# Head order in a pair's fourth tile, w3 w_out turned by half tiles, the later bias loads behind the barrier, and the first expert's tokens turned in the bilinear stage

**Trace summary.** One profiled execution on the slowest core, in us unless ns is written; L12 is line 12 of the kernel. 1 busy time (PEld: TensorE's weight loads), 2 busy tenths in 40 slices (PEclk: granted clock), 3 DMA queues, 4 the chain that ended last, 5 costly groups with the idle time before them and its releaser, 6 DMA issues. The chain is left out here.

```text
span 976.4 us, 19583 instructions
## 1 busy us (share of the span) xinstructions
PE 932.0 (95%) x7064; PEld 752.2 (77%) x7065; DVE 458.9 (47%) x1078; ACT 450.8 (46%) x891; POOL 304.5 (31%) x359
## 2 busy tenths in 40 slices
PE   4999999999999998999999999999699999999996
PEld 1555676666666667999999999998487887788874
DVE  6888567878787785501111111124645115511133
ACT  6667457777777774312121212124245225522243
POOL 0000067777777775202020202021222222222221
PEclk8999999999999999999999999999799999999998
DMA  6743642634526322100000000040464216511110
GB/s 204 225 156 116 192 111 70 181 88 128 144 67 177 80 58 87 44 34 1 33 0 32 0 32 0 31 174 22 150 269 161 96 33 206 200 53 43 43 34 26
DMA packets 109829, 92.87 MB, mean 95 GB/s; under 512 B 66685, under 2 KB 84223, under 8 KB 109760
## 3 DMA queue, kind: packets, MB, share of 16 engines
q1 hardware_dynamic: 106240, 81.19, 27.2%
q0 software_dynamic: 3520, 10.75, 3.2%
HBM read 71.58 MB, written 21.12 MB: 95 GB/s over the span
## 5 line engine op out<-in xcount | busy, mean ns | idle before, releaser
L1215 PE MATMUL psS<-mid,big 128*128 128x384 f32 x1152 | 201.3, 334 | 2.2 <-ACT big L962 1.9
L1215 PEld LDWEIGHTS psS<-mid,big 128*128 128x128 f32 x1152 | 199.6, 188 | 2.6 <-DVE mid L1029 2.0
L496 POOL TENSOR_TENSOR prob<-t,rinv 128x576 f32<-128x576 f32 x128 | 144.1, 1147 | 183.5 <-DVE rinv L615 183.5
L946 POOL TENSOR_TENSOR hlo<-prod,hhi 128x384 fp32r<-128x384 f32 x48 | 49.2, 1024 | 235.9 <-ACT hhi L979 235.9
L525 ACT ACTIVATE t<-t,tmin 128x576 f32<-128x576 f32 x144 | 110.0, 767 | 5.7 <-DVE tmin L592 5.7
L592 DVE CUSTOM_DVE_ANT_1 t<-psS,bias_t 128x576 f32<-128x576 f32 x144 | 104.4, 762 | 8.7 <-PE psS L668 7.4
L1447 DVE TENSOR_TENSOR htl<-psTO,hth 128x512 fp32r<-128x512 f32 x42 | 29.0, 691 | 145.4 <-ACT hth L1400 145.4
L1042 DVE TENSOR_TENSOR prod<-left,psS 128x384 f32<-128x384 f32 x48 | 26.6, 554 | 149.1 <-PE psS L1215 148.2
L668 PE MATMUL psS<-k,q 64*128 64x288 f32 x512 | 81.1, 435 | 0.9 <-ACT k L518 0.7
L727 PE MATMUL psTO<-pt,vraw 128*64 128x320 f32 (+1 forms) x512 | 79.3, 421 | 0.6 <-ACT xT L540 0.6
L979 ACT ACTIVATE hhi<-prod 128x384 fp32r<-128x384 f32 x48 | 25.2, 525 | 108.3 <-DVE prod L1042 108.3
(11 more groups left out here) (214 smaller groups left out, 1768.5 us busy)
## 6 DMA issues: line engine op xcount, KB each, us to landing
xT<-in_moe_w SPq DMA_DIRECT2D x56, 512.0 KB, 5.8
bias_scratch<-bias_t SPq DMA_DIRECT2D x12, 886.5 KB, 4.6
qraw<-in_q SPq DMA_DIRECT2D x64, 128.0 KB, 2.4
bias_t<-bias_scratch SPq DMA_DIRECT2D x16, 288.0 KB, 3.4
x_scratch<-x SPq DMA_DIRECT2D x18, 256.0 KB, 2.0
kraw<-in_k SPq DMA_DIRECT2D x32, 128.0 KB, 2.3
vraw<-in_v SPq DMA_DIRECT2D x32, 128.0 KB, 2.2
bias_t<-bias_scratch SPq DMA_DIRECT2D x16, 256.0 KB, 3.8
```

The lines of the kernel that those rows point to most:

```text
L496: pool.tensor_tensor(prob[:, w, e * S:(e + 1) * S], t[:, w, e, :], rinv[:, w, e:e + 1].broadcast_to([P, S]), ALU.mult).then_inc(normed, 1)
L946: pool.tensor_tensor(hlo[:, f, :], prod[:, f % 2, :], hhi[:, f, :].bitcast(F32), ALU.subtract).then_inc(h_lo, 1)
L1215: end = pe.matmul(o, w[:, i, k, f * P:(f + 1) * P], x[:, k, :], start=(z == 0), stop=(z == len(ops) - 1))
```

**Timings so far.**

| | us |
|---|---|
| median of 3 runs | 975.92 (975.5 to 977.7) |
| profiled execution, its own time | 978.27 |
| its span | 976.4 |
| TensorE matmul busy | 932.0 (95%) |
| VectorE busy | 458.9 (47%) |
| ScalarE busy | 450.8 (46%) |
| GpSimd busy | 304.5 (31%) |

**Reference program.**

```python
# attention: B, H, S, D = 4, 8, 576, 64; hidden 32
x = (np.log1p(np.abs(rel)) / np.log1p(np.maximum(pos[:, None], 1.0)))[..., None]
bias = np.maximum(x @ w1 + b1, 0.0) @ w2
scores = q @ k.T / np.sqrt(D) + bias
attn = exp(scores - max) / (sum + 1e-9);  x = attn @ v          # rows: 2304 tokens x 512
# bilinear: d_model 512, d_ff 1024
x = (((x @ moe_w1) * (x @ moe_w2)) @ moe_w3) @ moe_w_out
# experts: E = 8, d_ff 1024
logits = x @ w_gate;  e_idx = argmax(logits);  gate_w = softmax(logits)[e_idx]
eom = sigmoid(x @ w_output_gate)
out[mask] = gate_w * eom[e] * (np.maximum(x[mask] @ w1[e], 0.0) @ w2[e])
```

**Modification.** Five things change.

- In the fourth query tile of a pair (qt 3) the second head's bias, exponential and scores come first. TensorE turns q and k of the next pair's first head before the scores of the fifth tile instead of behind them, and in the third tile VectorE takes the sums after its bias addition.
- w3 w_out is turned by halves of 64 rows, two tiles at a time in four rounds, the first of them and the turns of the first q and k ahead of the barrier. The gate products take the gate weights as the stationary side, in two passes that write four row groups of one bank, and a product with ones adds the four groups up. They stand in the first pair.
- The first bias tile is loaded in the bias stage; the four later ones are loaded behind the barrier as before. The staging tile of the bias rows no longer lies over the first tile's room.
- The first expert's tokens are turned, and its block numbers read, at the end of the bilinear stage, ahead of the barrier.
- ScalarE makes one small activation on a zero tile at the start, before it waits for its tables of inputs, and the distance table is loaded first.

```diff
+    FIRST = (P - 1) // (CR * RR)
     WR = 4
     LAG = 6
 
     HI_AT = {2: (0, 1), 3: (2, 3), 4: (4, 5), 5: (6, 7)}
     LO_AT = {3: (0,), 4: (1,), 5: (2,), 6: (3,), 7: (4, 5), 8: (6, 7)}
 
-    room, at = a.bias_t[:, :, :, :].rearrange("p e t n -> p (e t n)"), 0
-    parts = []
-    for n in (2 * CR * BW, S, NR, NR):
-        parts.append(room[:, at:at + n])
-        at += n
-    stage, dist, inv, slope = parts
-    stage = stage.rearrange("p (k j w) -> p k j w", k=2, j=CR)
+
+    room = [a.bias_t[:, e, 1:QT, :].rearrange("p t n -> p (t n)") for e in range(2)]
+    stage = [x[:, 0:CR * BW].rearrange("p (j w) -> p j w", j=CR) for x in room]
+    inv, slope = (room[0][:, CR * BW + i * NR:CR * BW + (i + 1) * NR] for i in range(2))
+    dist, warm = sb("dist", [P, S], F32), sb("warm", [P, 1], F32)
     w1c, b1c, b1n = sb("w1c", [P, 1], F32), sb("b1c", [P, 1], F32), sb("b1n", [P, 1], F32)
     w2c, w2n = sb("w2c", [P, H], F32), sb("w2n", [P, U], F32)
     shift = sb("shift", [P, 1], F32)
...
@@ -142,9 +142,9 @@
             def by_row(x, n):
 
                 return bass.AP(x.tensor, 0, [[0, G], [n, U], [1, n]])
+            sp.dma_start(dist[:, :], a.dist).then_inc(tab_in, 16)
             sp.dma_start(inv[:, :], a.inv).then_inc(slope_in, 16)
             sp.dma_start(w1c[:, :], by_row(a.w1, 1)).then_inc(slope_in, 16)
-            sp.dma_start(dist[:, :], a.dist).then_inc(tab_in, 16)
             sp.dma_start(b1c[:, :], by_row(a.b1, 1)).then_inc(tab_in, 16)
             sp.dma_start(w2c[:, :], by_row(a.w2, H)).then_inc(w2_in, 16)
...
@@ -167,11 +167,17 @@
                     load_qk(sp, a, 0, 0, 0)
                 if c == WR // 2 + 1:
                     load_v(sp, a, 0, 0, 0)
+                if c == FIRST + 2:
+                    for k in range(2):
+                        sp.wait_ge(stored[k], 16 * ((FIRST - k) // 2 + 1))
+                    load_bias(sp, a, 0, 0)
 
         @block.gpsimd
         def _(pool):
+            pool.memset(warm[:, :], 0.0).then_inc(warm_zero, 1)
             pool.memset(w2n[:, :], 0.0).then_inc(w2_zero, 1)
             pool.memset(shift[:, :], 0.0).then_inc(w2_zero, 1)
+            pool.memset(a.gates[:, :, 2 * NE:U], 0.0).then_inc(a.g_in, 16)
             pool.memset(a.kraw[:, :, 4, :], 0.0).then_inc(q_zero, 1)
             pool.memset(a.vraw[:, :, QT - 1, :, :], 0.0).then_inc(q_zero, 1)
...
@@ -337,6 +346,44 @@
                     turn_w3(turned_at(step))
 
 
+            pe.wait_ge(a.qk_in[0], 16 * QK_LOADS)
+            pe.wait_ge(staged, NM)
+            for e in range(2):
+                turn_qk(pe, a, 0, e, e).then_inc(a.prep_tr, 1)
+            pe.wait_ge(w3_lo, 2 * KF)
+            pe.wait_ge(a.w3o_raw, 2)
+            turn_w3o(pe, a, 0).then_inc(a.g2_tr, 1)
+
+
+def turn_halves(pe, a, upper, lower, z, raw, halves=(0, 1)):
+
+    for half, bank in enumerate((upper, lower)):
+        if half in halves:
+            rows = slice(half * D, (half + 1) * D)
+            last = pe.transpose(bank[:, z[half] * D:(z[half] + 1) * D], raw[rows], a.ident[rows, rows])
+    return last
+
+
+def turn_qk(pe, a, par, e, room):
+
+    banks = a.psS[:, room, 0:512], a.psS[:, room, 512:1024]
+    for t in range(4):
+        turn_halves(pe, a, *banks, (t, t), a.qraw[:, par, e * 4 + t, :, :].rearrange("p w d -> p (w d)"))
+    turn_halves(pe, a, *banks, (4, 4), a.qraw[:, par, 8, :, :].rearrange("p w d -> p (w d)"), (e,))
+    for t in range(2):
+        turn_halves(pe, a, *banks, (5 + t, 5 + t + e), a.kraw[:, par, e * 2 + t, :])
+    return turn_halves(pe, a, *banks, (7, 5), a.kraw[:, par, 4, :], (e,))
+
+
+def turn_w3o(pe, a, r):
+
+    w3o_raw = a.xT[:, 0:KF * DM].rearrange("p (t n) -> p t n", t=KF)
+    for k in range(KD):
+        for z in range(2):
+            last = turn_halves(pe, a, a.psTO[:, r % 2 * 2, :], a.psTO[:, r % 2 * 2 + 1, :], (k * 2 + z,) * 2, w3o_raw[:, 2 * r + z, k * P:(k + 1) * P])
+    return last
+
+
 def load_qk(sp, a, b, c, par):
 
...
@@ -392,8 +439,11 @@
     SLOTS = FULL + 2
     pt = sb("pt", [P, 2, SLOTS, S], F32)
 
-    w3ot = pt[:, 1, :, :].rearrange("p s n -> p (s n)")[:, 0:KF * DM].rearrange("p (t n) -> p t n", t=KF)
-    w3o_raw = a.xT[:, 0:KF * DM].rearrange("p (t n) -> p t n", t=KF)
+
+    flat = pt[:, 1, :, :].rearrange("p s n -> p (s n)")
+    w3ot, quarters = flat[:, 0:KD * DF].rearrange("p (k m) -> p k m", k=KD), flat[:, KD * DF:KD * DF + DF]
+    w3ot_h = w3ot.rearrange("p k (t h i) -> p k t h i", h=2, i=D)
+    add_up = sb("add_up", [P, 2 * NE], F32)
     rsum, rinv = sb("rsum", [P, 2, 2], F32), sb("rinv", [P, 2, 2], F32)
     psS, xT = a.psS, a.xT
     qraw, kraw, vraw, qk_in, v_in = a.qraw, a.kraw, a.vraw, a.qk_in, a.v_in
...
@@ -423,6 +474,15 @@
     def units(qt):
 
         return 2 if qt < QT - 1 else 1
+
+    def heads(qt):
+
+
+        return range(units(qt)) if qt != 3 else (1, 0)
+
+    def place(qt, e):
+
+        return tuple(heads(qt)).index(e) + 1
 
     def later(n, par, qt, k):
 
@@ -456,7 +516,7 @@
...
@@ -518,10 +578,8 @@
                 act.activation(k4[:, par, e, e:3, 0, :], up[:, 5:8 - e, :], ACT.Copy).then_inc(qk_up, 1)
 
             def exp(n, par, qt, e):
-                if e == units(qt):
-                    return
                 w = (par + qt) % 2
-                act.wait_ge(biased, n * 2 * QT + 2 * qt + e + 1)
...
@@ -543,30 +601,31 @@
                 for qt in range(QT):
                     keep(n, par, qt)
                     if qt < QT - 2 or not last:
-                        exp(*later(n, par, qt, 2), 0)
-                    if qt == 2 and not last:
-                        prep_up(n + 1, 1 - par, 1)
-                    if qt < QT - 2 or not last:
-                        exp(*later(n, par, qt, 2), 1)
-                    if qt == 1 and not last:
-                        prep_up(n + 1, 1 - par, 0)
+                        nxt = later(n, par, qt, 2)
+                        for i, e in enumerate(heads(nxt[2])):
+                            exp(*nxt, e)
+                            if i == 0 and qt in (1, 2) and not last:
+                                prep_up(n + 1, 1 - par, qt - 1)
+                    if first and qt < 3:
+                        act.wait_ge(g2_mm, qt + 1)
+                        to = quarters[:, qt * 512:(qt + 1) * 512] if qt < 2 else a.g2raw[:, :]
+                        act.activation(to, psO[:, 0:512 if qt < 2 else KF * 2 * NE], ACT.Copy).then_inc(g2_ok, 1)
                     if qt in DONE and not (first and qt == 2):
                         out(n - DONE[qt][0], DONE[qt][1])
-            def turned_w3o(mt):
-                act.wait_ge(g2_tr, mt + 1)
-                act.activation(w3ot[:, mt, :], a.psTO[:, mt % 2, :], ACT.Copy).then_inc(g2_even, 1)
+
+            def turned_w3o(r):
+                act.wait_ge(g2_tr, r + 1)
+                act.activation(w3ot_h[:, :, 2 * r:2 * r + 2, 0, :], a.psTO[:, r % 2 * 2, :].rearrange("p (k t i) -> p k t i", k=KD, t=2), ACT.Copy).then_inc(g2_up, 1)
             for e in range(2):
                 prep_up(0, 0, e, room=e)
             turned_w3o(0)
+            turned_w3o(1)
+            for e in range(2):
+                exp(0, 0, 0, e)
             turned_w3o(2)
             for e in range(2):
-                exp(0, 0, 0, e)
-            turned_w3o(4)
-            for e in range(2):
                 exp(0, 0, 1, e)
-            turned_w3o(6)
-            act.wait_ge(g2_mm, 1)
-            act.activation(a.g2raw[:, :], psO[:, 0:KF * 2 * NE], ACT.Copy).then_inc(g2_ok, 1)
+            turned_w3o(3)
             run_pairs(act, pair)
             out(PAIRS - 1, 1)
...
@@ -580,10 +639,8 @@
                 dve.tensor_copy(k4[:, par, e, 0:2 + e, 1, :], low[:, 5:7 + e, :]).then_inc(qk_low, 1)
 
             def add_bias(n, par, qt, e, first=False):
-                if e == units(qt):
-                    return
-                w, u = (par + qt) % 2, n * 2 * QT + 2 * qt + e
-                if e == 0 and n % B == 0:
+                w, u = (par + qt) % 2, n * 2 * QT + 2 * qt + place(qt, e) - 1
+                if n % B == 0:
...
@@ -617,49 +674,40 @@
             def pair(n, par, first=False, last=False):
                 for qt in range(QT):
                     more, most = qt < QT - 1 or not last, qt < QT - 2 or not last
-                    if more:
+                    if more and qt != 2:
                         sums(*later(n, par, qt, 1))
                     if most:
-                        add_bias(*later(n, par, qt, 2), 0)
-                        add_bias(*later(n, par, qt, 2), 1)
+                        nxt = later(n, par, qt, 2)
+                        for e in heads(nxt[2]):
+                            add_bias(*nxt, e)
+                    if qt == 2:
+
+                        sums(*later(n, par, qt, 1))
                     keep(n, par, qt)
                     if qt in (1, 2) and not last:
                         prep_low(n + 1, 1 - par, qt - 1)
-            def turned_w3o(mt):
-                dve.wait_ge(g2_tr, mt + 1)
```

(176 more changed lines are left out.)

**Effect.** Run time stayed within half a per cent, down by 0.21%.

| | kernel before | changed kernel |
|---|---|---|
| first comparison, median | 976.71 us (19 runs) | 974.79 us (19 runs) |
| ratio to before | | 0.9979 (0.997 to 0.9988) |
| second comparison, another chip | 977.62 us (22 runs) | 974.97 us (11 runs), ratio 0.9961 (0.9945 to 0.9976) |
| all runs with a known clock | 977.57 us, mean clock 0.9846 (57) | 974.87 us, mean clock 0.9822 (30) |

The change makes the kernel 1.9 us faster in the first comparison and 2.7 us over all runs, not 5.7 us. Of the distance between the 970.2 us forecast and the first median, 0.8 us is not the change's at all: the forecast started from 975.92 us, the median of three runs of the kernel before, and 19 runs gave 976.71. The profiled executions differ by more, 976.4 and 971.5 us of span.

A forecast was written before the change was run, and what follows sets the result against it. TensorE was taken as packed in the bilinear stretch, its products untouched, but mostly waiting between the stages. Terms: 4 + 2 - 0.3 = 5.7 us off 975.9, so 970.2 us, between 965.5 and 974.5.

The forecast's parts named there:

- the prologue: Between bias and attention stage: first turn of probabilities near 119.5, 8 us earlier, less 4 us for gate products, 4 us net.
- the experts' start: Where the experts start: early turn puts the barrier behind gather and turn, VectorE splits weights later, a loss of 0.3 us.
- the pairs: In each head pair: second preparation's 0.2 us wait goes, 3.3 us in all, against perhaps 0.1 us a pair; 2 us net.
- the 4 given back: Gate products and their sum, now behind the first turns: two passes of 1.05 us and a sum of 1.9 us, 4 us.
- 17 us in which TensorE mostly waits: Between the stages, from the last w3 w_out split at 110.33 to the first turn of probabilities at 127.55.
- The strongest way to the other side: VectorE's later sums delay GpSimd, TensorE waits 0.5 us more in each of 16 pairs, plus 1 us at experts: 981.

**Why the prediction was wrong.**

**The main cause.** The prediction was 970.2 us, 5.7 us below the kernel before, within 965.5 to 974.5; the medians came out at 974.8 and 975.0, and over all runs the gain was 2.7 us. Two steps failed. The first is the one that tests bear out: the prediction counted the gate products, moved into the first pair, as the only cost of the earlier start, and put a wait for the second pair's q and k at nothing. TensorE stood 2.64 and 1.5 us for them in the two traces of the changed kernel, and with these loads issued in the bias stage the kernel took 970.31 us beside 977.80 of the kernel before, 4.6 us below the changed kernel's median.

The second is the clock, for which the prediction had no term. The 30 runs of the changed kernel had a mean granted clock of 0.9822, against 0.9846 in 57 runs of the kernel before. Over all runs of six kernels 0.001 of clock goes with 0.6 us; read at 0.985 the changed kernel is 4.4 us faster (977.5 against 973.1 us), and the lower clock stands for the 1.5 us that are missing from the mean. This split is a fit and no experiment, and the two steps overlap in it: taking the wait away raised the mean clock to 0.9853 too. Its 4.4 us are 1.3 us short of the 5.7; in the traces, the prologue gave 0.8 us less than forecast and the experts' start cost 0.4 us more, while the pairs gave 0.3 us more, so 0.9 us of it has a place.

**Where the clock goes.** In the trace of the changed kernel the wait for q and k ends at 125.67, and right behind it the windows view shows the granted clock at 0.51, the lower of its two levels (1.2 GHz):

```profile
118.00:126.00 8.00, 5.04 (x70) 2.86 (x72) 4.82 (x15) 4.46 (x10) 4.50 (x4) 1.00 0.66 139
126.40:129.60 3.20, 3.20 (x42) 2.22 (x41) 2.22 (x7) 2.66 (x7) 0.61 (x1) 0.51 0.59 134
372.20:375.40 3.20, 3.20 (x12) 3.20 (x12) 2.93 (x3) 0.00 (x0) 3.12 (x9) 0.51 0.78 226
```

The Trainium skill, "TensorE: Matmul & The Clock Gate", section "What's actually happening", says that the array's clock has only these two levels and follows how busy TensorE has been; the trace agrees as far as it shows the lower level behind a wait. But this stretch is not what sets the two kernels apart. The kernel before runs at the lower level between the stages as well; in its second trace TensorE's records leave no gap from 118 us up to that stretch. Its first and its second trace, from 100 to 135 us, and then the second one more closely:

```profile
100.00:135.00 35.00, 31.98 (x304) 25.45 (x302) 19.36 (x52) 15.14 (x35) 7.44 (x7) 0.90 0.56 158
100.00:135.00 35.00, 31.28 (x313) 24.54 (x302) 20.55 (x56) 15.55 (x38) 9.53 (x9) 0.95 0.57 157
125.70:129.10 3.40, 3.40 (x38) 2.66 (x34) 1.24 (x4) 2.21 (x5) 0.52 (x2) 0.50 0.54 131
```

The changed kernel has 0.95 and 0.91 in the same window, no less than the 0.90 and 0.95 of the kernel before; only with q and k loaded early is it 1.00. What is lower in every trace with the new prologue lies later, in one of two places. The last row of the first block above is the first place: in the first products of the bilinear layer, behind an idle time of 1.91 us that the kernel before has too, a half clock was seen in three traces of five with the new prologue (314.03 to 314.08 us from the first bilinear product to the gather), and in none of the three with the old one (313.04 to 313.08 us). The second place is the experts' start. The window from 675 to 705 us in the first trace of the kernel before, in the first and in the second trace of the changed kernel:

```profile
675.00:705.00 30.00, 21.85 (x98) 17.51 (x97) 21.68 (x51) 9.34 (x13) 5.32 (x6) 0.83 0.29 101
675.00:705.00 30.00, 20.14 (x94) 16.04 (x93) 20.07 (x38) 9.33 (x14) 5.84 (x8) 0.83 0.44 163
675.00:705.00 30.00, 20.05 (x90) 16.08 (x89) 19.68 (x37) 8.51 (x12) 4.82 (x8) 0.77 0.43 157
```

It is 0.77 in the two traces that are at full clock at the start of the bilinear layer, and in the one with the early loads, which has both, against 0.83 in all three with the old prologue. The two stretches of the timeline that hold these places, from the first bilinear product to the gather and from the experts' first product to the end, took 591.1 to 591.6 us together with the old prologue and 592.3 to 592.9 us with the new one (595.5 with the early loads). That is some 1.3 us more, near the 1.5 us that the fit puts down to the clock. Why the clock falls there more often when the attention stage ends earlier was not settled.

**The prologue: 4 us forecast, about 3 us measured, and the 4 given back were others.** The forecast had the first turn of probabilities 8 us earlier and gave 4 us back for the gate products. The first turn moved from 127.55 to 118.33 in one pair of traces and from 125.27 to 120.18 in the other (119.5 was forecast), and in the first pair the two gate passes took 1.06 us each (1.05 forecast) and the sum 1.96 us (1.9 forecast). The forecast's "17 us in which TensorE mostly waits" is not in the trace of the kernel before: from 108 to 131 us its waits view names one wait of TensorE, 2.2 us, and the gate products and turns fill most of the rest:

```profile
PE psS L653 <- PEq L137: 2.2, 1, 2.2
```

From the last w3 w_out products to the first output, two traces before took 36.33 and 34.91 us and two after 32.33 and 32.54. From the first turn to the first output it was 15.29 and 15.42 us before and 19.95 and 18.99 us after, so 3.6 to 4.7 us were given back, near the forecast 4. But with q and k loaded early the same stretch took 16.05 us, though it holds the same gate products: only 0.6 to 0.8 us of the give-back stay, and the rest went with the wait and with the low clock behind it. That the size of this term was near is luck. The step that failed is that giving back the products was the only cost: the sync engine issues twelve bias loads first, 5.94 us of issue, and then the twelve loads of q and k, the last of them at 123.75, while TensorE now wants them at 123. In the kernel before the last of these loads was issued later still, at 125.35, but TensorE took them only at 132.62. With the head order put back as before, so with the new prologue and the early turn of the tokens alone, the kernel took 977.51 us in the median, that of the kernel before, and 976.45 in the mean.

```profile
110.13 5.94 SPq L414 DMA_DIRECT2D bias_t<-bias_scratch  x12
...
116.11 1.14 SPq L395 DMA_DIRECT2D qraw<-in_q  x2
...
123.75 0.46 SPq L400 DMA_DIRECT2D kraw<-in_k  x1
```

The last issue ends at 124.21 and TensorE goes on at 125.67. The Trainium skill, "DMA: Bandwidth & Descriptors", section "Anatomy of one DMA — SWDGE (gpsimd) path", puts about 2.0 us of a transfer that GpSimd issues down to a cost that does not grow with its bytes. These loads are issued by the sync engine; the trace's list of DMA issues has 2.3 us to landing for k loads of 128 KB and 1.9 us for those of 16 KB, so an eighth of the bytes saves 0.4 us, and a cost of that kind shows here too.

**The pairs: right, 2 us forecast, 2.3 us in the traces.** The prediction expected that the preparation ahead of the fifth tile's scores ends its 0.2 us of wait in each pair, against a new 0.1 us elsewhere (3.3 less 1.6 us, so 1.7, which it rounded up). The fourteen waits for ScalarE's k, 3.3 us, are gone. The pair went from 15.44 to 15.23 us (185.29 and 182.72 us over twelve pairs), 2.8 us over the 27 steps between the first and the 28th output, and the last pairs gave 0.5 us back, where TensorE waits 1.2 us for GpSimd instead of 0.5; that the later sums cause it was not tested. With this part alone the kernel took 973.60 us against 977.80; put back, it cost 2.6 us in the median (977.51 against 974.87).

**The experts: sign right, size too small.** A loss of 0.3 us was forecast for turning the first expert's tokens ahead of the barrier. The barrier now waits for the gather and for the turn, VectorE's splits begin 5.44 us after the gather's issue instead of 3.97, and the first product, which needs the second of them, came 0.7 us later than before. Only 0.3 us of it came back in the trace with the turn behind the barrier, and that kernel's median, 974.72 us, is that of the changed one.

**The strongest way to the other side did not happen.** The prediction feared 0.5 us of wait in every pair from VectorE's later sums. The waits of TensorE show none inside the pairs and 1.2 us for GpSimd in the last one.

**What to carry to other kernels.**

When a start is pulled forward by several microseconds, look at who loads for the next step but one: what arrived in time before, here the second pair's q and k behind twelve bias loads in one queue, becomes a wait that eats up part of the lead. Compare medians together with the mean granted clock of the runs, and do not rest a gain on one trace of each: two traces of one kernel lay 2.7 us apart here, more than the change was worth in the first comparison. Do not take the time at equal clock for the worth of a change: a wait can lengthen the time and lower the clock together, and with the early loads the time fell and the clock rose. And before a low-clock stretch in the changed kernel is called its loss, look for it in the kernel before. Where a barrier is held longer (here until the gather lands), count the cost for the engine that is needed next behind it, here VectorE, and not for the one that is spared.

**What the runs showed of the hardware.**

The time of a run goes with its mean granted clock: over 123 runs of six kernels the fit gives 0.6 us for 0.001, with a scatter of 1.2 us. It holds best for the kernel before (57 runs, correlation -0.89) and hardly for the changed kernel with the old head order (12 runs, -0.14), whose times fall into two groups at one clock. The mean clock of single runs went from 0.977 to 0.987 in the changed kernel. The mean clock is not a property of the chip alone: kernels with nearly the same instructions had means from 0.9817 to 0.9853 beside each other on one chip. A short stretch at the lower level at the start of the bilinear layer cost 1.0 us each time that it appeared.
